# Up projections as 2x2 block products with seven multiplications, one layer after the other

**Profile.** How to read it: one execution, slowest core, us unless ns; L and a number is a source line. 1 busy time by engine, 2 the same in 40 slices (tenths; PEclk the granted TensorE clock), 3 DMA queues, 4 the chain that set the end, 5 groups by cost and what they waited for, 6 DMA issues and landing times.

```text
span 1127.2 us, 13714 instructions
## 1 busy us (share of the span) xinstructions
PE 1113.2 (99%) x4878; PEld 915.6 (81%) x4878; DVE 544.4 (48%) x892; ACT 530.2 (47%) x880; POOL 0.8 (0%) x7
## 2 busy tenths in 40 slices
PE   7999999999999999999999999999999999999998
PEld 6788888888888888888888888888888888888876
DVE  6886444444544544544544544544444444444444
ACT  6666444444444544544544544544444444444433
POOL 0000000000000000000000000000000000000000
PEclk9999999999999999999999999999999999999999
DMA  8750000100100100100100100100000010000000
GB/s 304 264 174 32 19 1 0 36 0 0 36 0 0 36 0 0 36 0 0 36 0 0 36 0 0 36 0 0 18 18 0 0 36 0 0 19 1 1 19 19
DMA packets 17889, 33.27 MB, mean 30 GB/s; under 512 B 1488, under 2 KB 11728, under 8 KB 17872
## 3 DMA queue, kind: packets, MB, share of 16 engines
q1 hardware_dynamic: 17872, 33.04, 8.9%
HBM read 26.88 MB, written 6.16 MB: 29 GB/s over the span
## 4 chain that ended last, share of the span: by engine, by line
PE 97%; DVE 1%; DMA 1%; ACT 0%; issue 0%; SPq 0%; DVEq 0%
PE bank L296 32%; PE bank L297 31%; PE bank L298 31%; PE bank L305 2%; DMA qk<-in_k 1%; SPq L233 0%; DVE g L687 0%; DVE g_lo L691 0%; DVE qk_lo L590 0%; ACT qk_hi L461 0%; ACT g_hi L521 0%; ACT g L515 0%; SPq L229 0%; PE bank L333 0%; DVE s_row L630 0%
## 5 line engine op out<-in xcount | busy, mean ns | idle before, releaser
L687 DVE TENSOR_TENSOR g<-bank,g 128x502 f32<-128x502 f32 x192 | 130.7, 681 | 494.2 <-ACT g L515 494.2
L296 PE MATMUL bank<-g_hi,wo_hi 128*128 128x502 f32 x768 | 300.4, 391 | 1.3 <-DVE g_lo L691 1.3
L298 PE MATMUL bank<-g_hi,wo_lo 128*128 128x502 f32 x768 | 300.0, 391 | 0.0
L297 PE MATMUL bank<-g_lo,wo_hi 128*128 128x502 f32 x768 | 299.7, 390 | 0.0
L505 ACT ACTIVATE g<-bank 128x502 f32<-128x502 f32 x192 | 113.6, 592 | 321.7 <-PE bank L298 320.3
L515 ACT ACTIVATE g<-bank 128x502 f32<-128x502 f32 x192 | 113.7, 592 | 173.6 <-PE bank L298 172.7
L296 PEld LDWEIGHTS bank<-g_hi,wo_hi 128*128 128x128 f32 x768 | 144.1, 188 | 36.0 <-DVE g_lo L691 2.5
L297 PEld LDWEIGHTS bank<-g_lo,wo_hi 128*128 128x128 f32 x768 | 144.8, 189 | 30.1
L298 PEld LDWEIGHTS bank<-g_hi,wo_lo 128*128 128x128 f32 x768 | 144.5, 188 | 30.0
L296 PE MATMUL bank<-v_hi,w_hi 128*128 128x502 f32 x384 | 150.2, 391 | 0.0
L297 PE MATMUL bank<-v_lo,w_hi 128*128 128x502 f32 x384 | 150.0, 391 | 0.0
(11 more groups left out here) (72 smaller groups left out, 615.8 us busy)
## 6 DMA issues: line engine op xcount, KB each, us to landing
v_raw<-in_vT SPq DMA_DIRECT2D x12, 502.0 KB, 3.9
qk<-in_q SPq DMA_DIRECT2D x15, 384.0 KB, 3.7
qk<-in_k SPq DMA_DIRECT2D x15, 384.0 KB, 5.0
out_yT<-y SPq DMA_DIRECT2D x22, 251.0 KB, 2.2
stage<-in_w_in SPq DMA_DIRECT2D x8, 512.0 KB, 5.1
stage<-in_w_out SPq DMA_DIRECT2D x8, 512.0 KB, 4.1
out_yT<-y SPq DMA_DIRECT2D x2, 247.0 KB, 2.1
edge<-in_q SPq DMA_DIRECT2D x1, 256.0 KB, 2.9
```

Source lines behind the costliest of these rows:

```text
L296: pe.matmul(out, a_hi, x_hi, start=start and i == 0, stop=False, **more)
L297: pe.matmul(out, a_hi, x_lo, start=False, stop=False, **more)
L298: last = pe.matmul(out, a_lo, x_hi, start=False, stop=stop and i == len(operands) - 1, **more)
L687: dve.tensor_tensor(g2[:, m % 2, :], h2[m % 2], g2[:, m % 2, :], ALU.max).then_inc(g2_ready, 1)
```

**Timings so far.**

| what | before |
|---|---|
| time, median of 3 runs | 1127.99 us (1127.97 to 1128.57) |
| span of the profiled execution | 1127.2 us |
| TensorE matmul busy | 1113.2 us, 99%, 4,878 matmuls |
| VectorE busy | 544.4 us, 48%, 892 instructions |
| ScalarE busy | 530.2 us, 47%, 880 instructions |
| chain of waits that ended last | TensorE 97% |
| data moved | 33.27 MB |
| DMA queue of instructions | 10 packets, 0.16 MB |

**Task.**

```python
def _attn_ref(q, k, v, tau):
    qn = q / (np.linalg.norm(q, axis=1, keepdims=True) + 1e-06)
    kn = k / (np.linalg.norm(k, axis=1, keepdims=True) + 1e-06)
    s = kn.transpose(0, 2, 1) @ qn / tau
    s = s - s.max(-1, keepdims=True)
    a = np.exp(s)
    a /= a.sum(-1, keepdims=True) + 1e-09
    return (v @ a).astype(np.float32)

def _moe_ref(x, w_in, w_out):
    r = np.maximum(x @ w_in, 0.0)
    return ((r * r) @ w_out).astype(np.float32)

def _moe2_ref(x, w_in, w_out):
    h = x @ w_in
    return (np.maximum(0.01 * h, h) @ w_out).astype(np.float32)
```

**Change tried.** The up projection of two token tiles by two hidden blocks is a 2x2 block product over the two channel blocks. Before, it took eight block multiplications; now it takes seven, on operands some of which are sums of blocks (four sums S1 to S4 of weight blocks, four sums T1 to T4 of token blocks). A block multiplication is three matmuls of 128x128 by 128x502. The intermediate results are chained through three PSUM banks: ScalarE copies the first product into a second bank, where TensorE adds on top of it, and two intermediate results are kept in SBUF (`p5`, `u2`) and added by VectorE. One such step is a window: 8 windows for each group of two tiles, 6 groups for each layer, 96 windows in all. The down projection is as before, three passes on each of the four results and two output blocks, for the window before.

All groups go through layer 1 first; its output is stored to DRAM and loaded again for layer 2. Operand sums and splits of the next group are spread over the windows of a group (`extras`). Weights of layer 2 replace those of layer 1 in the same SBUF buffers during the last windows of layer 1 and the first two of layer 2. The hardware loops over tiles are gone; all windows are written out. The tensors now stand at fixed SBUF offsets.

In the windows of layer 1, `bank_a` is free for the next window after ScalarE's relu, `bank_d` as well; in layer 2, after VectorE's maximum.

```diff
+A11, A12, A22, S1, S2, S3, S4 = range(7)
+B11, B21, T3, B22, T1, T2, T4 = range(7)
+B12 = T3
+
+SPLIT_ORDER = (B11, B21, B22, T1, T2, T4, T3)
+
+C11, C22, C21, C12 = range(4)
+ROW = {C11: 0, C22: 1, C21: 1, C12: 0}
+TOK = {C11: 0, C22: 1, C21: 0, C12: 1}
...
+        win_hi = at("win_hi", [P, QUADS, 7, P], F32R, o_win_hi)
+        win_lo = at("win_lo", [P, QUADS, 7, P], F32R, o_win_lo)
+        xop_hi = [at("xop_hi0", [P, 7, TW], F32R, o_xh0), at("xop_hi1", [P, 7, TW], F32R, o_xh1)]
+        xop_lo = [at("xop_lo0", [P, 7, TW], F32R, o_xl0), at("xop_lo1", [P, 7, TW], F32R, o_xl1)]
+        raw = at("raw", [P, 7, TW], F32, o_raw)
+        out_buf = at("out_buf", [P, CB, 2, TW], F32, o_out)
+        wout_hi = at("wout_hi", [P, FB, C], F32R, o_wout_hi)
+        wout_lo = at("wout_lo", [P, FB, C], F32R, o_wout_lo)
+        g = at("g", [P, 4, TW], F32, o_g)
+        g_hi = at("g_hi", [P, 4, TW], F32R, o_ghi)
+        g_lo = at("g_lo", [P, 4, TW], F32R, o_glo)
+        u2 = at("u2", [P, TW], F32, o_u2)
+        p5 = at("p5", [P, TW], F32, o_p5)
...
+        bank_a, bank_c, bank_d = (banks[i][:, 0:TW] for i in (0, 1, 2))
+        acc = [[banks[4 + 2 * j + o][:, 0:TW] for j in range(2)] for o in range(CB)]
...
-            def up1(T, m, first=False):
...
-            def both(T):
...
-            with nc.Fori(1, LAST, engines=[mybir.EngineType.PE], hint_back_edge=True) as T:
-                both(T)
...
+            def product(Q, bank, a, b, start):
+                G, quad = divmod(Q, QUADS)
+                return three_passes(bank, [(win_hi[:, quad, a, :], win_lo[:, quad, a, :],
+                                            xop_hi[G % 2][:, b, :], xop_lo[G % 2][:, b, :])],
+                                    start=start, skip_group_check=True)
+            def down(Q, tile):
+                G, quad = divmod(Q, QUADS)
+                j, m = TOK[tile], 2 * quad + ROW[tile]
+                if tile == C11:
+                    pe.wait_ge(down_split, G // GROUPS * QUADS + quad + 1)
+                if quad == 0 and tile in (C11, C22):
+                    if G > 0:
+                        pe.wait_ge(out0_made[j], G)
+                        pe.wait_ge(out1_made[j], G)
                     else:
+                        pe.wait_ge(fold_scaled[0], UNITS // CB)
+                        pe.wait_ge(fold_scaled[1], UNITS // CB)
+                pe.wait_ge(g_split[tile], Q + 1)
+                for o in range(CB):
+                    cut = slice(o * P, (o + 1) * P)
+                    last = three_passes(acc[o][j], [(wout_hi[:, m, cut], wout_lo[:, m, cut],
+                                                     g_hi[:, tile, :], g_lo[:, tile, :])],
+                                        start=quad == 0 and tile in (C11, C22),
+                                        stop=quad == QUADS - 1 and tile in (C21, C12))
+                last.then_inc(down_done[tile], 1)
+            def window(Q):
+                G, quad = divmod(Q, QUADS)
+                if quad == 0:
+                    pe.wait_ge(x_split, 7 * (G + 1))
+                if quad % 2 == 0:
+                    pe.wait_ge(up_split, 3 * (G // GROUPS * PAIRS + quad // 2 + 1))
+                if Q > 0:
+                    wait_c11_taken(pe, Q - 1)
+                    product(Q, bank_a, A11, B11, True).then_inc(p1_ready, 1)
+                    pe.wait_ge(c12_made, Q)
+                    product(Q, bank_c, S1, T1, True).then_inc(p5_ready, 1)
+                    down(Q - 1, C11)
+                else:
+                    pe.wait_ge(fold_scaled[0], 2)
+                    pe.wait_ge(fold_scaled[1], 1)
+                    product(Q, bank_a, A11, B11, True).then_inc(p1_ready, 1)
+                    product(Q, bank_c, S1, T1, True).then_inc(p5_ready, 1)
+                pe.wait_ge(seeded, Q + 1)
+                product(Q, bank_d, S2, T2, False).then_inc(u2_ready, 1)
+                product(Q, bank_a, A12, B21, False).then_inc(c11_ready, 1)
+                if Q > 0:
+                    down(Q - 1, C22)
+                pe.wait_ge(u2_kept, Q + 1)
+                product(Q, bank_d, S3, T3, False).then_inc(u3_ready, 1)
+                pe.wait_ge(p5_kept, Q + 1)
+                product(Q, bank_c, S4, B22, False).then_inc(p35_ready, 1)
+                if Q > 0:
+                    down(Q - 1, C21)
+                pe.wait_ge(c22_made, Q + 1)
+                product(Q, bank_d, A22, T4, False).then_inc(c21_ready, 1)
+                if Q > 0:
+                    down(Q - 1, C12)
+            for Q in range(WINDOWS):
+                window(Q)
+            for tile in (C11, C22, C21, C12):
+                down(WINDOWS - 1, tile)
...
+            for n in range(3):
+                x_high(0, n)
+            fold_scale(0)
+            for n in range(3, 5):
+                x_high(0, n)
+            fold_scale(1)
+            up_high(0)
+            for n in range(5, 7):
+                x_high(0, n)
+            fold_scale(2)
+            fold_scale(3)
+            down_high(0)
...
+            def extras(Q):
+                G, quad = divmod(Q, QUADS)
+                if G == 0 and quad < 6 and quad % 2 == 0:
+                    up_high(quad // 2 + 1)
+                if G == 0 and quad < 7:
+                    down_high(quad + 1)
+                late = Q - (SECOND - QUADS) - 2
+                if 0 <= late < QUADS:
+                    if late % 2 == 0:
+                        up_high(PAIRS + late // 2)
+                    down_high(QUADS + late)
+                if G + 1 < ALL_GROUPS and quad < 7:
+                    x_high(G + 1, quad)
+            def window(Q):
+                G, quad = divmod(Q, QUADS)
+                act.wait_ge(p1_ready, Q + 1)
+                if Q > 0:
+                    wait_c21_taken(act, Q - 1)
+                act.activation(bank_d, bank_a, ACT.Copy).then_inc(seeded, 1)
+                act.wait_ge(p5_ready, Q + 1)
+                if Q > 0:
+                    act.wait_ge(c22_made, Q)
+                act.activation(p5[:, :], bank_c, ACT.Copy).then_inc(p5_kept, 1)
+                if Q > 0:
+                    g_high(Q - 1, C12)
+                act.wait_ge(u2_ready, Q + 1)
+                if Q > 0:
+                    act.wait_ge(c12_made, Q)
+                act.activation(u2[:, :], bank_d, ACT.Copy).then_inc(u2_kept, 1)
+                act.wait_ge(c11_ready, Q + 1)
+                if Q > 0:
+                    act.wait_ge(g_split[C11], Q)
+                if Q < SECOND:
+                    act.activation(g[:, C11, :], bank_a, ACT.Relu).then_inc(c11_relu, 1)
+                    act.wait_ge(c11_relu, Q + 1)
+                    act.activation(g[:, C11, :], g[:, C11, :], ACT.Square).then_inc(g_made[C11], 1)
+                else:
+                    act.activation(g[:, C11, :], bank_a, ACT.Copy, scale=SLOPE).then_inc(c11_scaled, 1)
+                extras(Q)
+                g_high(Q, C11)
+                g_high(Q, C22)
+                if Q > 0 and quad == 0:
+                    out_first(G - 1, 0)
+                act.wait_ge(c21_ready, Q + 1)
+                if Q > 0:
+                    act.wait_ge(g_split[C21], Q)
+                if Q < SECOND:
+                    act.activation(g[:, C21, :], bank_d, ACT.Relu).then_inc(c21_relu, 1)
+                    act.wait_ge(c21_relu, Q + 1)
+                    act.activation(g[:, C21, :], g[:, C21, :], ACT.Square).then_inc(g_made[C21], 1)
+                else:
+                    act.activation(g[:, C21, :], bank_d, ACT.Copy, scale=SLOPE).then_inc(c21_scaled, 1)
+                if Q > 0 and quad == 0:
+                    out_first(G - 1, 1)
+                g_high(Q, C21)
+            for Q in range(WINDOWS):
+                window(Q)
...
+            def up_add(n):
+                upper, lower = up_blocks(n)
+                a11, a12 = upper[:, :, 0, :], upper[:, :, 1, :]
+                a21, a22 = lower[:, :, 0, :], lower[:, :, 1, :]
+                s1, s2, s3, s4 = (wsum[:, :, i, :] for i in range(4))
+                if n >= PAIRS:
+                    dve.wait_ge(up_loaded, 16 * (n - PAIRS + 1))
+                else:
+                    dve.wait_ge(fold_scaled[0], n + 1)
+                    dve.wait_ge(fold_scaled[1], n + 1)
+                dve.tensor_tensor(s1, a21, a22, ALU.add).then_inc(up_sums, 1)
+                dve.tensor_tensor(s3, a11, a21, ALU.subtract).then_inc(up_sums, 1)
+                dve.wait_ge(up_sums, 4 * n + 1)
+                dve.tensor_tensor(s2, s1, a11, ALU.subtract).then_inc(up_sums, 1)
+                dve.wait_ge(up_sums, 4 * n + 3)
+                dve.tensor_tensor(s4, a12, s2, ALU.subtract).then_inc(up_sums, 1)
+            def up_low(n):
+                upper, lower = up_blocks(n)
+                hi = up_places(win_hi, n)
+                lo = up_places(win_lo, n)
+                dve.wait_ge(up_hi, 3 * n + 1)
+                dve.tensor_tensor(lo[0], upper, hi[0].bitcast(F32), ALU.subtract).then_inc(up_split, 1)
```

(226 more changed lines are left out.)

444 lines of the change are left out of this document (166 added, 278 removed).

**Predicted.** The prediction took TensorE to bound the kernel: 1128 - 66 + 15 + 12 + 5 + 2 = 1096 us, set to 1094 because the boundary estimate was likely high; range 1072 to 1118 us.

**Effect.** The edit saved 4.2% of the run time.

| what | before | after |
|---|---|---|
| time, median | 1127.98 us | 1080.28 us (1080.01 to 1081.43) |
| ratio after / before | | 0.9582, 95% interval 0.9568 to 0.9595 |
| span of the profiled execution | 1127.2 us | 1078.6 us |
| TensorE busy | 1113.2 us | 1047.4 us |
| VectorE busy | 544.4 us, 48% | 734.6 us, 68% |

What follows compares the result with a forecast made beforehand.

Steps and rivals of the forecast that it cites:

- the four costs: Time given back: late C22 additions 15 us, the start 12, group boundaries 5, the last store 2.
- 288 matmuls go, 65.8 us, all on the path: Up projections over 96 windows: 21 matmuls replace 24, removing 288 matmuls, 65.8 us, all on the path.
- the longest loop in layer 2 is 9.7 us: Layer-2 windows: loop from seed through VectorE's list to next seed estimated at 9.7 us, under 10.29, so no stalls.
- The way to a slower kernel: Every window waits about 1 us more on seed or C22's addition: 96 us more, 1190 us; chance of slower 0.11.
- Seven windows in which VectorE prepares a pair of up weights lose 2.2 us each, 15 us: Seven windows: weight sums and splits stand ahead of C22's addition on VectorE, about 2 us late; 7 x 2.2 = 15 us.
- The start costs 12 us: Before the first product, 5 us of VectorE work bare; window 0 lacks down products to fill its chain, 7 us.
- Group boundaries cost 5 us: Draining accumulators at group boundaries adds two operations to each engine: 11 x 0.5, about 5 us.
- The larger last store costs 2 us: At the kernel's end, the last store is larger: 2 us.

**Why the kernel got faster, and by how much more than was forecast.**

The main cause is the number of matmuls: 288 fewer, at 0.228 us each, on an engine that was busy for all of a steady stretch before and is so after. Run by itself: with an eighth product put back into every window but the first (a window is one step of the new kernel, 45 matmuls and 10.24 us), and nothing else changed, the time rose by 68.6 us to 1148.9 us, above the 1128.0 us before. So the seven products bring more than the whole gain of 47.7 us, and everything else in the change costs about 20 us.

The forecast was 1094 us with a range of 1072 to 1118 us; 1080.3 us was measured. Direction and main mechanism held; the four costs were put too high, and two small gains were not seen. Point by point:

- *288 matmuls go, 65.8 us, all on the path.* They went; 65.7 us by the pace before. All on the path was shown by the eighth product, each of whose matmuls was paid in full.
- *Ordinary windows run without stalls; the longest loop in layer 2 is 9.7 us, under a window of 10.29.* Held: a window takes 10.23 to 10.24 us. The loop itself was not measured as a whole. In one window of layer 2, ScalarE's scaling of C11 (one of the four result blocks of a window) starts at 858.41 us and its next seed (the copy of the first product into the bank on which TensorE goes on adding) at 865.84 us, 7.43 us later; the seed ends at 866.41 us, 0.67 us before the matmul that needs it starts at 867.08 us. The way to a slower kernel, a longer loop in every window, did not come, but by 0.67 us only.
- *Seven windows in which VectorE prepares a pair of up weights lose 2.2 us each, 15 us.* The mechanism was right: TensorE waits there for VectorE's addition that makes the result block C22 and frees its bank, which stands behind sums and splits of weights. But window 0 is one of the seven, and it was charged a second time under the start. The six others lost 12.1 us between starts of matmuls, 1.8 us in five of them and 3.2 us in the first window of layer 2, where six times 2.2 makes 13.2 us. (The table of waits has 10.5 us for the six; it counts from the modelled end of the last matmul.) With VectorE's splits of weights moved behind the additions, five of the six waits went and the sixth fell to 0.7 us, yet the kernel took 1074.6 us and only 5.7 us came back: the maximum in the first window of layer 2 then came late, the next seed held TensorE for 3.8 us, and matmuls at the lower clock behind it cost another 1.7 us. With the splits last in layer 2 as well, the kernel took 1071.0 us.
- *The start costs 12 us (5 for operands, 7 for window 0).* In sum near, in its parts not, and partly by luck: the first product came 1.9 us later than before, and window 0, the first, lasted 12.4 us where 4.8 would do, 7.6 us. 5.0 us of that is one wait behind VectorE's list, where an operand sum stood for 3.35 us on a load of tokens; 2.4 us is the lower clock, which cost 1.4 us more in window 1. Neither the load nor the clock was in the forecast. With VectorE's and ScalarE's work of window 0 reordered and the splits last in layer 2, the kernel took 1066.3 us against 1071.0 without the reordering.
- *Group boundaries cost 5 us.* This step failed. Over five boundaries in layer 1 a window still averages 10.24 us, over five in layer 2 10.23 us, and TensorE has no wait at any of them. Two more operations on each engine fitted into the slack: VectorE, the busier in layer 2, works 72.48 us in 100, some 7.4 us of a window's 10.24. Busy time of engines that were not the limit had been charged.
- *The larger last store costs 2 us.* From TensorE's last matmul to the end it takes 1078.6 - 1074.3 = 4.3 us, before 1127.2 - 1123.1 = 4.1 us: about 0.3 us by the unrounded starts.
- Not in the forecast: the pace fell from 0.2281 to 0.2275 us per matmul, 2.6 us over 4,320 of them, and the kernel before lost 3.9 us beyond its pace that are gone, 2.1 us of them around three waits on VectorE's last splits. Why the pace is shorter is not settled. Writing the loops out does not do it alone: the kernel with the eighth product is written out too, and its windows of 48 matmuls take 10.95 us, 0.2281 us each. The grouping of the matmuls was not tried by itself.

Read from starts of matmuls these terms add up: -65.7 - 2.6 - 3.9 + 1.9 + 7.6 + 1.4 + 12.1 + 0.6 (one wait on a seed in layer 2) + 0.3 = -48.3 us, against 48.6 us between the two spans.

**What to carry to other kernels.**

Where the matrix engine is full, as here, removing matmuls pays their full pace even if a helper engine goes from 48% to 68% busy, as long as the longest loop through them stays under one window; work out that loop from starts, not from busy shares. What is given back sits in the few irregular windows: on an in-order engine, put work that nobody waits for behind the result that TensorE needs next, and then look which consumer it now delays, on the other helper engine too. Work of an idle engine that fits into a window's slack should be charged nothing. And count what a wait costs between starts of matmuls, with the lower clock behind it where there is one.

**What the runs showed of the hardware.**

- The granted clock fell to 0.50, with matmuls 0.42 us apart, at or behind waits of TensorE of 2.4 to 5.0 us and behind none of the waits of 1.5 us. The length of a wait did not decide it alone: a wait of 2.93 us in the first window of layer 2 was followed by 1.00 in the changed kernel, and with an eighth product in each window the same wait was followed by 0.50 for about 3 us, some 1.5 us lost. With window 0 reordered the clock fell only after a wait of 3.85 us was over.
- The Trainium skill, "TensorE: Matmul & The Clock Gate", section "Wait — 56ns, not 53.3ns?", states for matmuls back to back N / 1.2 GHz at the low clock and N / 2.4 GHz plus about 2.5 ns at the full one. For 502 columns an estimate from it is 418 ns, and the trace agrees (0.42 us); at the full clock the estimate is 212 ns, and the traces show 227.5 to 228.1 ns. For these three-pass float32r products the measured pace is what counts.
- Written out, the windows of all engines raised the traffic of the instruction queues from 0.22 to 0.80 MB, and no steady stretch shows time without a matmul for it.
